# Chunked attention ahead of a gated MLP: chunks instead of heads on the partitions of q, k and v

## The diff under test

The 64 partitions of q, k and v in a half of the array now belong to a chunk (c), and the two heads of a couple (e) lie beside each other in a partition. Each load of a tile is four transfers whose contiguous pieces are 64 floats (256 bytes); before it was one transfer with 4 KB of q and k, or 2 KB of v, per partition. In the scores and values products rows go by c and columns by e. The turned probabilities and the values' output now share banks 6 and 7: the first half of each bank holds the turned ones, the second half the output, where before bank 6 and bank 7 held one each. The turn step therefore waits in addition for `x_lo` of the tile before it.

```diff
-        qk_in = put("qk_in", [P, 2, 2, DM], F32)
-        v_in = put("v_in", [P, 3, DM], F32)
+        qk_in = put("qk_in", [P, 2, 2, 2, KC, CH], F32)
+        v_in = put("v_in", [P, 3, 2, KC, CH], F32)
...
+        pt_ps = ps[:, 6:8, 0:KC * CH]
+        o_ps = ps[:, 6:8, KC * CH:2 * KC * CH].rearrange("p c (h n) -> p c h n", n=CH)
...
-                sp.dma_start(qk_in[:, t % 2], qkv[m, t, :, 0:2]).then_inc(qk_landed[t % 2], 16)
+                for c in range(2):
+                    for e in range(2):
+                        src = qkv[m, t, e * CH:(e + 1) * CH, 0:2].rearrange("p x (h c n) -> p c (x h) n", h=KC, c=2)[:, c]
+                        sp.dma_start(qk_in[c * CH:(c + 1) * CH, t % 2, e].rearrange("p x h n -> p (x h) n"), src).then_inc(qk_landed[t % 2], 16)
...
-                sp.dma_start(v_in[:, t % 3], qkv[m, t, :, 2]).then_inc(v_landed[t % 3], 16)
+                for c in range(2):
+                    for e in range(2):
+                        src = qkv[m, t, e * CH:(e + 1) * CH, 2].rearrange("p (h c n) -> p c h n", h=KC, c=2)[:, c]
+                        sp.dma_start(v_in[c * CH:(c + 1) * CH, t % 3, e], src).then_inc(v_landed[t % 3], 16)
...
-                    nc.scalar.copy(pt_sb[:], ps[:, 6]).then_inc(turn_copied, 1)
+                    nc.scalar.copy(pt_sb[:].rearrange("p (g n) -> p g n", g=2), pt_ps).then_inc(turn_copied, 1)
...
-                                rows, cols = slice(e * CH, (e + 1) * CH), slice(c * CH, (c + 1) * CH)
-                                last = nc.tensor.matmul(s_ps[cols, e, h], q[rows, h, cols], k[rows, h, cols],
+                                rows, cols = slice(c * CH, (c + 1) * CH), slice(e * CH, (e + 1) * CH)
+                                last = nc.tensor.matmul(s_ps[cols, c, h], qk_in[rows, t % 2, e, 0, h], qk_in[rows, t % 2, e, 1, h],
                                                         start=True, stop=True)
...
                     if not (first and n == 0):
                         pe.wait_ge(turn_copied, n)
+                        pe.wait_ge(x_lo, n)
                     for h in range(KC):
-                        last = nc.tensor.transpose(ps[:, 6, h * P:(h + 1) * P],
+                        last = nc.tensor.transpose(ps[:, 6 + h // 2, h % 2 * P:(h % 2 + 1) * P],
...
-                                rows, cols = slice(e * CH, (e + 1) * CH), slice(h * P + c * CH, h * P + (c + 1) * CH)
-                                last = nc.tensor.matmul(ps[rows, 7, cols], v[rows, h, c], pt_sb[rows, cols],
-                                                        start=True, stop=True)
+                                rows, cols = slice(c * CH, (c + 1) * CH), slice(e * CH, (e + 1) * CH)
+                                last = nc.tensor.matmul(o_ps[cols, c, h], v_in[rows, t % 3, e, h],
+                                                        pt_sb[rows, h * P + e * CH:h * P + (e + 1) * CH], start=True, stop=True)
```

More of the change, by code:

```diff
@@ L507, in attention @@
                         act.wait_ge(u_done, NU * m)
-                    nc.scalar.copy(xT[:, 0, :, t * P:(t + 1) * P], ps[:, 7].rearrange("p (c n) -> p c n", c=KC)).then_inc(x_hi, 1)
+                    nc.scalar.copy(xT[:, 0, :, t * P:(t + 1) * P].rearrange("p h (c n) -> p h c n", c=2),
+                                   o_ps.rearrange("p c h n -> p h c n")).then_inc(x_hi, 1)
             def run(i, m, steps):
@@ L658, in attention @@
                     dve.wait_ge(x_hi, n + 1)
-                    nc.vector.tensor_tensor(xT[:, 1, :, t * P:(t + 1) * P], ps[:, 7].rearrange("p (c n) -> p c n", c=KC),
-                                            xT[:, 0, :, t * P:(t + 1) * P], ALU.subtract).then_inc(x_lo, 1)
+                    hi, lo = (xT[:, part, :, t * P:(t + 1) * P].rearrange("p h (c n) -> p h c n", c=2) for part in range(2))
+                    nc.vector.tensor_tensor(lo, o_ps.rearrange("p c h n -> p h c n"), hi, ALU.subtract).then_inc(x_lo, 1)
             def run(i, m, steps):
@@ L797, in attention @@
                 if step == "scores":
-                    pe.wait_ge(qk_landed[t % 2], 16 * ((5 - t % 2) * m + t // 2 + 1))
+                    pe.wait_ge(qk_landed[t % 2], 64 * ((5 - t % 2) * m + t // 2 + 1))
                     if not (first and n == 0):
@@ L801, in attention @@
                     pe.sem_inc(pe_waited, 1)
-                    q, k = (qk_in[:, t % 2, x].rearrange("p (h n) -> p h n", h=KC) for x in range(2))
                     for h in range(KC):
@@ L820, in attention @@
                 elif step == "values":
-                    pe.wait_ge(v_landed[t % 3], 16 * (3 * m + t // 3 + 1))
+                    pe.wait_ge(v_landed[t % 3], 64 * (3 * m + t // 3 + 1))
                     pe.wait_ge(turn_copied, n + 1)
@@ L825, in attention @@
                     pe.sem_inc(pe_waited, 1)
-                    v = v_in[:, t % 3].rearrange("p (h c d) -> p h c d", h=KC, c=2)
                     for h in range(KC):
```

## What the kernel has to compute

```python
q_c = q.reshape(B, H, nc, chunk, D)          # chunk = 64; k and v likewise
scores = scale * np.matmul(q_c, k_c.transpose(0, 1, 2, 4, 3))
scores = scores - np.max(scores, axis=-1, keepdims=True)
attn = np.exp(scores)
attn = attn / (np.sum(attn, axis=-1, keepdims=True) + 1e-09)
out = np.matmul(attn, v_c)
```

## Where the time went without the edit

| | |
|---|---|
| time, median of 3 runs (lowest to highest) | 1397.95 us (1396.84 to 1398.05) |
| span of the profiled execution | 1394.8 us |
| TensorE matmul busy | 1372.3 us, 98% |
| VectorE busy | 496.8 us, 36% |
| ScalarE busy | 343.6 us, 25% |
| GpSimd busy | 133.2 us, 10% |
| share of TensorE in the chain that ended last | 96% |

### Profiler output for the unedited kernel

The page is one execution under the profiler, slowest core; times in us unless marked ns, Lnnn a source line. Parts: engine busy times, 40 slices in busy tenths (PEclk is TensorE's granted clock), DMA queues, the critical chain, the costliest instruction groups (busy, mean ns, idle before and its releaser), DMA issues.

```text
span 1394.8 us, 22598 instructions
## 1 busy us (share of the span) xinstructions
PE 1372.3 (98%) x9202; PEld 1238.9 (89%) x9202; DVE 496.8 (36%) x863; ACT 343.6 (25%) x673; POOL 133.2 (10%) x127
## 2 busy tenths in 40 slices
PE   6999999999999999999999999999999999999998
PEld 5899889889988988999899999998999999999987
DVE  7959247733934461121322121322121322121322
ACT  4433333333333452111221111221111221111221
POOL 3412111210221236000000000000000000000000
PEclk9999999999999999999999999999999999999999
DMA  8224302320320442020201020201020111020111
GB/s 302 60 69 123 114 1 87 114 75 12 127 84 19 174 156 93 1 68 1 76 16 46 1 68 1 68 23 47 1 68 0 54 37 46 0 69 0 46 46 46
DMA packets 35219, 85.16 MB, mean 61 GB/s; under 512 B 3504, under 2 KB 3632, under 8 KB 34352
## 3 DMA queue, kind: packets, MB, share of 16 engines
q1 hardware_dynamic: 32240, 74.25, 16.0%
q0 software_dynamic: 2880, 9.44, 1.7%
HBM read 64.80 MB, written 18.87 MB: 60 GB/s over the span
## 4 chain that ended last, share of the span: by engine, by line
PE 96%; DVE 1%; issue 1%; DMA 1%; POOL 0%; ACT 0%
PE ps L790 29%; PE ps L792 28%; PE ps L791 28%; PE ps L831 3%; PE ps L807 2%; PE ps L948 1%; PE ps L817 1%; PE ps L944 1%; PE ps L932 1%; PE ps L931 1%; PE ps L891 1%; PE ps L890 1%; PE ps L955 1%; POOL gt L448 0%; DMA xg<-x 0%
## 5 line engine op out<-in xcount | busy, mean ns | idle before, releaser
L765 DVE SCALAR_TENSOR_TENSOR hid_l<-ps,hid_h 128x384 fp32r<-128x384 f32 x192 | 107.0, 557 | 666.8 <-ACT hid_h L623 666.8
L623 ACT ACTIVATE hid_h<-ps 128x384 fp32r<-128x384 f32 x192 | 94.4, 492 | 704.9 <-PE ps L792 704.9
L790 PE MATMUL ps<-ug,c_h 128*128 128x384 f32 x768 | 258.8, 337 | 0.5 <-issue 0.5
L792 PE MATMUL ps<-ug,c_l 128*128 128x384 f32 x768 | 259.1, 337 | 0.0
L791 PE MATMUL ps<-ug,c_h 128*128 128x384 f32 x768 | 257.9, 336 | 0.0
L790 PE MATMUL ps<-c,hid_h 128*128 128x512 f32 x576 | 229.4, 398 | 0.0
L792 PE MATMUL ps<-c,hid_l 128*128 128x512 f32 x576 | 226.9, 394 | 0.0
L791 PE MATMUL ps<-c,hid_h 128*128 128x512 f32 x576 | 226.2, 393 | 0.0
L790 PEld LDWEIGHTS ps<-ug,c_h 128*128 128x128 f32 x768 | 144.3, 188 | 8.8 <-issue 0.9
L791 PEld LDWEIGHTS ps<-ug,c_h 128*128 128x128 f32 x768 | 144.2, 188 | 8.0
L792 PEld LDWEIGHTS ps<-ug,c_l 128*128 128x128 f32 x768 | 144.0, 188 | 0.0
(11 more groups left out here) (114 smaller groups left out, 1849.2 us busy)
## 6 DMA issues: line engine op xcount, KB each, us to landing
qk_in<-in_qkv SPq DMA_DIRECT2D x36, 512.0 KB, 4.1
zx_raw<-x SPq DMA_DIRECT2D x45, 256.0 KB, 2.7
xg<-x SPq DMA_DIRECT2D x14, 768.0 KB, 4.9
v_in<-in_qkv SPq DMA_DIRECT2D x36, 256.0 KB, 3.3
x<-y_sb POOLq DMA_DIRECT2D x36, 256.0 KB, 2.3
out<-o_sb SPq DMA_DIRECT2D x36, 256.0 KB, 2.2
c_raw<-in_w_c SPq DMA_DIRECT2D x8, 1024.0 KB, 6.6
wi_raw<-in_w_in SPq DMA_DIRECT2D x2, 1024.0 KB, 7.3
```

The lines of the kernel that those rows point to most:

```text
L623: nc.scalar.activation(hid_h[:, f % 2], ps[:, f % 2, 0:GN], ACT.Relu).then_inc(hid_hi, 1)
L765: nc.vector.scalar_tensor_tensor(out=hid_l[:, f % 2], in0=ps[:, f % 2, 0:GN], scalar=0.0, in1=hid_h[:, f % 2], op0=ALU.max, op1=ALU.subtra ...
L790: nc.tensor.matmul(outs, lh, rh, start=first, stop=False)
L792: return nc.tensor.matmul(outs, ll, rh, start=False, stop=last)
```

## Forecast, written ahead of the run

The prediction took TensorE to bound the kernel where the change acts. Values, the wait in the first and later pairs, and loads summed as -15.9 + 6 + 3 + 1.5 = -5.4 us, so 1392.5 us, range 1383 to 1408.

## Measured

Change in run time: +0.24%.

The kernel after takes 1400.84 us (median of 10 runs, 1397.81 to 1402.82) against 1396.90 us before (10 runs). The ratio is 1.0024, with a 95% interval of 1.0015 to 1.0034: it is slower by 0.24%, some 4 us. The profiled execution took 1401.11 us and spans 1399.2 us.

A forecast was written before the change was run, and what follows sets the result against it.

The forecast's parts named there:

- Values (the 1152 products of probabilities and v) in four quarters of the array: Value products on TensorE: expected at the cost of scores, 42.7 - 26.8 = 15.9 us less, 0.44 us per tile.
- The new wait of turn: TensorE's turn waiting for the previous tile's VectorE copy: 6 us for the first pair, 3 us for three later pairs.
- The loads: Loads of q, k, v in 256 byte pieces: they keep up, only the first tile lands some 1.5 us later, all exposed.
- The price of a piece: Time of a 256 byte piece on a DMA engine: expected 15 to 30 ns; loads keep up under 31 ns.
- the strongest way to a slower kernel: Loads at 40 ns a piece: 7.7 us per tile against 5.9, 30 us more, 1422 us; slower overall had chance 0.27.

## Looking back

### Why the prediction was wrong

The prediction was 1392.5 us, faster; the kernel took 1400.84 us, slower.

- **Values (the 1152 products of probabilities and v) in four quarters of the array, 15.9 us less: right.** The prediction set them at the cost of scores, the 1152 products of q and k. Their busy time fell from 42.7 to 25.9 us, 16.8 us less. The mechanism was right too.
- **The new wait of turn (the transposes of the probabilities) for the VectorE copy of the tile before, 9 us in all: right in size.** Put into the kernel before by itself, it cost 5.4 us. With the old way of loading put back into the changed kernel, values were busy for 25.3 us, 17.4 us less than before, and the time was 7.2 us below before, so 10.2 us of the saving were eaten. TensorE waited 13.9 us for the copy there, against 9.8 us in the kernel with the wait alone. That it waits more because its faster values meet VectorE's backlog sooner fits these numbers and was not tested by itself. The prediction without its load term, -15.9 + 6 + 3 = -6.9 us, is close to what that kernel did.
- **The loads, 1.5 us: this step failed.** The prediction said that the loads keep up if a 256 byte piece takes under 31 ns on a DMA engine, and that only the first tile comes later, by some 1.5 us. The first scores did start 1.62 us later, but that is in part luck: the prediction had it from the pieces alone, which in one transfer per load brought 1.16 us (5.74 against 4.58 us), while four transfers of large pieces brought 1.52 us (6.10 us). What failed is that nothing else would be late. With whole loads put back alone the kernel took 1389.84 us, 7.2 us under the 1397.03 us of before in those runs, where the changed kernel is 3.9 us over the 1396.90 us of its own. **This is the main cause of the outcome: loading a tile by eight transfers of 256 byte pieces costs 11.1 us in place of 1.5, more than the 7.2 us that the rest of the change brings.**

The price of a piece was not the mistake. The DMA queue's share rose from 16.0% of 1394.8 us to 19.0% of 1399.2 us, so 0.19 x 1399.2 - 0.16 x 1394.8 = 42.7 us per engine, or 1.2 us per tile. Before, 48 KB per engine and tile took 2.4 us, at the queue's mean of 2.3 KB in 0.111 us. So a piece costs about (2.4 + 1.2) / 192 = 19 ns, an estimate, well under 31 ns and within the 15 to 30 ns that were expected. Two things were missing:

- The prediction did not count the transfers. SyncE, which issues all loads, was held 0.6 us or more by each of eight transfers, at least 4.8 us per tile. With the pauses between them a tile took 7.1 us of its queue in the second pair, where TensorE could have taken a tile every 5.8 us. Before it was two of 0.333 us. The same number of transfers with pieces of 1 KB still cost 6.2 us. One transfer per load with pieces of 256 bytes cost 3.9 us, so the small pieces are a part of the cause, at the start, where the DMA engines were full.
- The prediction looked at a steady tick (the work of one tile, 5.9 us) and at the first tile, not at what stands behind the loads on the same queue. At the start the weights do. The first were issued at 9.06 us in place of 2.27, the second at 16.80 in place of 6.61; ScalarE waited 5.56 us for the first, and the third tile's q and k came 5.1 us too late for TensorE. The first v product began at 27.70 us in place of 21.05. Of the 11.1 us, 7.5 us were lost before the second pair's attention began.

A part of the 11.1 us is the clock. In the profiled execution TensorE's granted clock fell to 0.50 for some 3.5 us after 35.24 us, which costs some 1.7 us. Both kernels with only one half of the new way of loading had such a fall as well, and the one with the old way had none.

As the strongest way to a slower kernel the prediction named pieces of 40 ns, which would make the loads of all 27 tiles of the later pairs late and cost 30 us. The side was right and the reason was not: a piece took some 19 ns, and scores waited 20.9 - 17.1 = 3.8 us in all in the later pairs.

The Trainium skill, in "DMA: Bandwidth & Descriptors", section "Issuing engines are not separate DMA queues", calls the time to initiate a DMA usually small against the DMA itself. This trace has it otherwise for eight transfers per tile: at least 4.8 us of issue, against the 3.6 us per tile (2.4 + 1.2, the estimate above) for which the pieces keep a DMA engine at work. The Trainium skill, on the same page under "Rules for kernel authors", advises against cutting a transfer into two that go to disjoint halves of the partitions, as both use the same engines, and for one large transfer in place of many. The run with four transfers of 64 partitions and large pieces in place of one agrees: it is 6.2 us slower.

The change adds the wait on VectorE's copy because the turned probabilities and the values' output now share banks. The Trainium skill, in "PSUM — Partial Sum Buffer", section "PSUM bank collisions raise a hardware error", wants accesses of two engines kept apart by bank and quadrant of partitions, not by address; no run here shows that error, and the change without this wait was not tried.

### What to carry to other kernels

Count the transfers as well as their bytes: the time from one transfer's start on the issuing queue to the next one's, times the transfers of a tile, should fit in the time of a tile, and at the start all that stands behind them on the queue is late by it. The hold alone is not enough to count: here eight of 0.6 us fit in 5.8 us, and with their pauses they took 7.1 us. An excess is not paid at once where the loads run ahead: with pieces of 1 KB, 6.5 us per tile cost nothing in the later pairs, and 7.1 us cost 2.7 us there. Where the layout of the DRAM array is free, a change of the layout on chip can be paid there, so that a load stays one transfer of long pieces; here that turned a loss of 3.9 us into a gain of 7.2 us. And a shared buffer makes a new order between engines, whose price depends on the kernel around it: 5.4 us with the slow values and some 10 us with the fast ones.

### What the runs showed of the hardware

- A transfer of q and k over 64 partitions held SyncE's queue for 0.6 us, whether its pieces were of 256 bytes or 1 KB (medians 0.599 and 0.621 us); one over 128 partitions held it for 0.333 us with 4 KB per partition and for 0.380 us with 16 pieces of 256 bytes. With the DMA engines near their full share, one transfer was held for 5.15 us.
- 32 products of 64x64 took 1.15 us in two quarters of the array and 0.69 us in four, so four gave 1.7 times the rate and not twice.
- A short wait of TensorE was followed by a lower clock, but not each time. In the kernel after, TensorE waited 2.05 us for q and k until 35.24 us. The windows around that read (us, TensorE busy, weight loads, VectorE, ScalarE and GpSimd busy, granted clock, DMA share, GB/s):

```profile
33.00:35.00 2.00, 0.19 (x2) 0.00 (x0) 1.27 (x4) 0.86 (x2) 0.33 (x1) 1.00 1.24 172
35.20:37.00 1.80, 1.76 (x65) 1.67 (x65) 0.75 (x2) 0.00 (x0) 0.03 (x1) 0.59 0.65 143
37.00:38.80 1.80, 1.80 (x7) 1.45 (x5) 1.80 (x4) 1.72 (x3) 0.00 (x0) 0.50 0.86 192
39.00:41.00 2.00, 2.00 (x12) 1.60 (x11) 1.90 (x4) 0.41 (x2) 1.58 (x1) 1.00 0.33 74
```

For some 3.5 us the granted clock was at or near 0.50, which is the level of 1.2 GHz, and then it was 1.00 (2.4 GHz) again. Work of 3.5 us at half the rate is some 1.7 us at the full one, so wait and lower clock together cost nearly twice the wait. The kernel with one transfer of small pieces had such a fall too, after a wait of 2.76 us that ended at 42.50 us, and the one with four transfers of large pieces after one of 2.70 us that ended at 44.26 us. The changed kernel with whole loads did not, though it waited 2.77 us until 39.35 us:

```profile
39.00:41.00 2.00, 1.65 (x11) 1.68 (x12) 1.90 (x5) 1.83 (x3) 1.06 (x1) 1.00 0.00 0
```

So some 1.7 us of the loss of each of the three kernels against whole loads, in these profiled executions, went to the clock. Each kernel has one profile, and whether the falls come with the loads in every execution stays open.
- The clock column does not show the cold start. It reads 1.00 from the first microsecond on, but the v products of 512 columns took 0.63 us each until about 25 us in the kernel before and 32 us in the kernel after, and 0.40 us from there on.
